# Domain experts, routing and routed blocks in one program, with routing in three batches

### Which function is being tuned?

```python
x = attention(q, k, v, proj)            # 2 x 8 heads, 768 rows, width 64, masked by hash bucket
p = domain_probs / (domain_probs.sum(-1, keepdims=True) + 1e-9)
x = sum(p[:, e:e+1] * (np.maximum(x @ w1[e], 0) @ w2[e]) for e in range(4))       # F = 1024
noisy = x @ w_gate + np.log1p(np.exp(x @ w_noise)) * noise                        # 8 experts
top2 = np.argpartition(-noisy, 2, axis=1)[:, :2]
w = softmax_of(noisy at top2)
for e in range(8):
    for k in range(2):
        mask = top2[:, k] == e
        out[mask] += w[mask, k, None] * (np.maximum(x[mask] @ w1b[e], 0) @ w2b[e])
```

### Which lines change?

Domain experts, routing and blocks become one program, `mixtures`, with all buffers at fixed addresses. In the last domain expert, routing of token groups 0 and 1 is a batch each, and groups 2 and 3 are the third. Each expert has a region of 1536 rows in `xs` (8 x 1536 rows of 2 KB, all of them zeroed in six stores of 4 MB during the domain experts), so that a row's place does not need the other experts' counts. A table maps blocks to regions. Blocks 0 and 1 are always expert 0's and stand ahead of the loop. The zeroing stores of attention are gone, and its `bits` step stands earlier in VectorE's order.

```diff
-SLOTS = (PAIRED + E2 * (P - 1)) // P
+SLOTS = 32
-    xs = nc.dram_tensor("sorted_x", ((SLOTS + 1) * P, DM), F32).ap()
+    xs = nc.dram_tensor("sorted_x", (E2 * ROWS, DM), F32).ap()
 # attention, sync
-                sp.dma_start(cleared[:, bass.ds(pr * per_pair, per_pair), :], zero...).then_inc(xs_cleared, 16)
+            sp.wait_ge(qk_split, 2 * HEADS)
+            sp.wait_ge(misc_filled, prep_index(PAIRS - 1, 1, 0, 5) + 1)
             sp.dma_start(unit.w1raw[:], unit.w1v[0, 0]).then_inc(unit.w1_loaded, 16)
 # attention, vector
+                    if early is not None and early[1][0] == "prep" and early[1][2] >= 4:
+                        bits(parity(early[1], s), early[1][2], early[0])
                     for b in range(2):
                         low(n, b, s // 3 % 2, i)
 # mixtures, sync
+            def clear(part):
+                sp.dma_start(cleared[:, bass.ds(part * 4, 4), :],
+                             zero[:].unsqueeze(1).to_broadcast([P, 4, 2048])).then_inc(xs_cleared, 16)
...
+            sp.wait_ge(y_ready, HT * G_ALL)
+            sp.wait_ge(waits_ready, 1)
+            counts = [sp.value_load(wait_for[0][0:1, g - 1:g], min_val=16, max_val=112) for g in range(1, TG)]
+            for g in range(1, TG):
+                sp.wait_ge(scattered[g], counts[g - 1])
+            sp.wait_ge(scattered[0], 16 + 96)
+            sp.dma_start(xrow[:], xs[0:P, :]).then_inc(x_loaded, 16)
 # mixtures, gpsimd
+            pool.wait_ge(place_ready, 1)
+            scatter(0)
+            pool.wait_ge(place_ready, 2)
+            scatter(1)
+            pool.wait_ge(h_ready, FC * G_ALL)
+            pool.wait_ge(raw_first[1], 32)
+            split(e2h, e2l, slice(4096, 6144), raw[1], 6)
+            pool.wait_ge(place_ready, 3)
+            scatter(2)
+            scatter(3)
...
+            turn(1, 1)
 # mixtures, tensor, end of the last domain expert
+                for r in range(2):
+                    G, g = LAST + r + 1, GROUPS - 2 + r
+                    for fc in range(FC):
+                        hidden_part(G, g, fc)
+                        if fc == 0 and r == 1:
+                            rank(0)
+                        if fc >= 1:
+                            logits(r, fc - 1)
+                        turn(r, fc)
+                    pe.wait_ge(h_lo, (G - 1) * FC + FC)
+                    for tile in range(HT):
+                        for n in range(3):
+                            out_third(G - 1, g - 1, tile, n)
+                            if (tile, n) == (0, 1):
+                                logits(r, KC - 1)
+                            if (tile, n) == (0, 2):
+                                turn_back(r)
+                G, g = G_ALL - 1, GROUPS - 1
+                pe.wait_ge(h_lo, G * FC + FC)
+                for tile in range(HT):
+                    for n in range(3):
+                        out_third(G, g, tile, n)
+                        if (tile, n) == (0, 1):
+                            rank(1)
+                            turn(2, 0)
+                        if (tile, n) == (1, 0):
+                            logits(2, 0)
+                            turn(2, 1)
...
+                turn(3, 0)
+                turn(3, 1)
+                logits(2, 3)
+                turn(3, 2)
+                turn(3, 3)
+                logits(3, 0)
+                turn_back(2)
+                for c in range(1, KC):
+                    logits(3, c)
+                turn_back(3)
+                rank(2)
 # mixtures, tensor, blocks
+            turn_x(0)
+            expert_hidden(0)
+            turn_h(0)
+            expert_out(0)
+            turn_x(1)
+            expert_hidden(1)
+            turn_x(2)
+            turn_h(1)
+            pe.wait_ge(tables_ready, 1)
 # mixtures, vector, last domain groups
+                for r in range(2):
+                    G, g = LAST + r + 1, GROUPS - 2 + r
+                    for fc in range(FC):
+                        low(G, g, fc)
+                        if fc == 0 and r == 1:
+                            find_places(0)
+                        x_low(r, fc)
+                    gather(e, G - 1, g - 1, 0)
+                    take_parts(r, 0)
+                    noisy(r)
+                    gather(e, G - 1, g - 1, 1)
+                    choose(r)
+                    gather(e, G - 1, g - 1, 2)
+                G, g = G_ALL - 1, GROUPS - 1
+                find_places(1)
+                set_waits(0)
...
+                take_parts(3, HT)
+                noisy(2)
+                choose(2)
+                find_places(2)
...
+            set_waits(1)
+            slot_x_low(0)
+            make_tables()
```

More of the change, by code:

```diff
@@ L23 @@
 PAIRS = HEADS // 2
+assert D == 64 and QT == 6
 STEPS = 2 * QT
@@ L38, with __init__, at, stack @@
 TINY = 1e-9
+ROWS = B * S
+SPAN = 65536 // 4
 SMALL = float(2.0 ** -126)
 N_CONST = 20
+class Map:
+    def __init__(self, nc):
+        self.nc = nc
+        self.base = (nc.sbuf_base + 31) // 32 * 32
+        self.small = 24 * 1024
+        self.chunk = self.small + 8000
+        self.raw1 = self.chunk + 7680
+        self.raw0 = self.raw1 + 8192
+        self.weights = self.raw0 + 8192
+        self.x = self.weights + 49152
+        self.h = self.x + 49152
+        self.second = self.h + 24576
+        self.end = self.second + 32768 + 512
+        assert self.base + self.end <= nc.sbuf_top
+        self.taken = {}
+    def at(self, name, shape, dt, offset):
+        return self.nc.alloc_sbuf_tensor_at(name, shape, dt, offset=self.base + offset)
+    def stack(self, start, stop, prefix=""):
+        at = [start]
+        def take(name, shape, dt=F32):
+            size = 4
+            for n in shape[1:]:
+                size *= n
+            offset = at[0]
+            at[0] += (size + 31) // 32 * 32
+            assert at[0] <= stop, (name, at[0], stop)
+            return self.at(prefix + name, shape, dt, offset)
+        return take
 def f(ap):
@@ L81, with attention @@
 COPIES = 6
-def attention(nc, q, k, v, proj, xh, xl, ident, one, acc, xs, ys, unit):
+def attention(nc, q, k, v, proj, xh, xl, ident, one, acc, unit, m):
     ctx = ExitStack()
     with ctx:
-        def sb(name, shape, dt=F32):
-            return ctx.enter_context(nc.sbuf_tensor(name, shape, dt))
+        first = m.stack(m.weights + 16384, m.x)
+        second = m.stack(m.h, m.end)
+        rows = m.stack(m.raw0, m.weights)
+        scaled = m.stack(m.chunk, m.raw1 - 4096)
         def ps(name, shape):
@@ L117, in attention @@
[L117 to L128, removed]
+        qkraw = [rows(f"qkraw{j}", [P, 2, QT, D]) for j in range(2)]
@@ new lines, in attention @@
+        cat = [m.at(f"cat{j}", [P, 2, QT, 2 * D], F32, m.raw1 - 4096 + 6144 * j) for j in range(2)]
+        qT, kN, k2, qmask, kmask = ([first(f"{name}{j}", [P, S], F32R) for j in range(2)]
+                                    for name in ("qT", "kN", "k2", "qmask", "kmask"))
+        pj = rows("pj", [P, 4, P], F32R)
+        bitsT = [second(f"bitsT{j}", [P, S]) for j in range(2)]
+        vraw = [(first, second)[j](f"vraw{j}", [P, QT, D]) for j in range(2)]
+        vcat = [second(f"vcat{j}", [P, QT, 2 * D], F32R) for j in range(2)]
@@ L726, in experts, with mixtures @@
-def experts(nc, tag, w1, probs_in, unit, routing, gates, xh, xl, acc, one):
-    E = w1.shape[0]
+def mixtures(nc, unit, m, acc, xh, xl, ident, one, small, probs_in, n_experts, w_gate, w_noise, noise, w1b, w2b,
+             xs, ys, out):
+    E, G_ALL = n_experts, n_experts * 2 * TG
+    GROUPS = 2 * TG
+    FK = F // P
+    LAST = G_ALL - 3
+    BATCHES = ((0, HT), (HT, HT), (2 * HT, 2 * HT))
     ctx = ExitStack()
     with ctx:
-        def sb(name, shape, dt=F32):
-            return ctx.enter_context(nc.sbuf_tensor(f"{tag}_{name}", shape, dt))
@@ L753, in experts @@
[L753 to L761, removed]
+        w1h = [unit.w1h, m.at("m1_w1h1", [P, KC, FH], F32R, m.second)]
+        w1l = [unit.w1l, m.at("m1_w1l1", [P, KC, FH], F32R, m.second + 8192)]
+        w2h, w2l = ([m.at(f"m1_w2{c}{j}", [P, FC, DM], F32R, (m.weights, m.second)[j] + 16384 + 8192 * n)
+                     for j in range(2)] for n, c in enumerate("hl"))
@@ new lines, in mixtures @@
+        hh, hl = ([m.at(f"m1_h{c}{j}", [P, FC, HALF], F32R, m.h + 6144 * (2 * j + n)) for j in range(2)]
+                  for n, c in enumerate("hl"))
+        zero = m.at("zero", [P, 2048], F32, m.weights + 32768)
+        given = m.stack(m.chunk, m.raw1)
+        praw = given("m1_praw", [P, TT * E])
+        total, safe, inv = (given(f"m1_{n}", [P, TT]) for n in ("total", "safe", "inv"))
+        wraw = given("rt_wraw", [P, KC, 2 * E2])
+        gates = small("m1_gates", [P, TT * E])
+        nz = small("rt_nz", [P, TT, E2])
@@ new lines, in mixtures @@
+        wcat = small("rt_wcat", [P, KC, 4 * E2], F32R)
+        lower = small("rt_lower", [P, P])
+        ones = small("rt_ones", [P, P])
+        count = small("rt_count", [P, SLOTS + 8])
```

(251 more changed lines are left out.)

1156 lines of the change are left out of this document (493 added, 663 removed).

### Where does the old version spend its time?

The page is one execution under the profiler, slowest core; times in us unless marked ns, Lnnn a source line. Parts: engine busy times, 40 slices in busy tenths (PEclk is TensorE's granted clock), DMA queues, the critical chain, the costliest instruction groups (busy, mean ns, idle before and its releaser), DMA issues. The chain is left out here.

```text
span 1321.6 us, 19756 instructions
## 1 busy us (share of the span) xinstructions
PE 1181.9 (89%) x6228; PEld 1039.9 (79%) x6229; DVE 529.8 (40%) x1111; ACT 414.9 (31%) x848; POOL 599.8 (45%) x297
## 2 busy tenths in 40 slices
PE   5999999997899999999999999950599999999991
PEld 4888888886799999999999999840488888888871
DVE  6999999993322222222222222254011111111112
ACT  3888888882111111111111111030122322322222
POOL 4344555445322222222222200055899696996823
PEclk9999999997899999999999999985699999999996
DMA  4444444451111000010010000033354333442335
GB/s 115 119 101 114 122 122 121 104 162 65 64 32 33 32 32 33 32 32 32 32 34 0 0 1 0 0 128 135 112 175 139 131 145 133 138 172 103 125 114 198
DMA packets 56295, 115.07 MB, mean 87 GB/s; under 512 B 6848, under 2 KB 22976, under 8 KB 56256
## 3 DMA queue, kind: packets, MB, share of 16 engines
q1 hardware_dynamic: 40768, 65.27, 16.8%
q0 software_dynamic: 11456, 41.95, 9.2%
q10 hardware_dynamic: 4032, 7.34, 1.5%
HBM read 73.77 MB, written 27.00 MB: 76 GB/s over the span
## 5 line engine op out<-in xcount | busy, mean ns | idle before, releaser
L858 ACT ACTIVATE m_hh<-m_psH 128x384 fp32r<-128x384 f32 x128 | 63.0, 492 | 468.0 <-PE m_psH L819 468.0
L884 DVE SCALAR_TENSOR_TENSOR m_hl<-m_psH,m_hh 128x384 fp32r<-128x384 f32 x128 | 71.3, 558 | 206.6 <-ACT m_hh L858 206.6
L896 DVE SCALAR_TENSOR_TENSOR acc<-m_psY,gates,acc 128x512 f32<-128x512 f32 x84 | 63.1, 751 | 165.4 <-PE m_psY L834 165.4
L49 POOL TENSOR_TENSOR m_w1h<-m_w1raw,one 128x2048 fp32r<-128x2048 f32 x8 | 28.8, 3603 | 203.6 <-PE m_psH L819 203.6
L819 PE MATMUL m_psH<-xh,m_w1h 128*128 128x384 f32 x512 | 111.9, 341 | 10.4 <-DVE m_hl L884 5.9
L819 PE MATMUL m_psH<-xh,m_w1l 128*128 128x384 f32 x512 | 110.9, 339 | 0.0
L819 PE MATMUL m_psH<-xl,m_w1h 128*128 128x384 f32 x512 | 110.8, 339 | 0.0
L834 PE MATMUL m_psY<-m_w2l,m_hh 128*128 128x512 f32 x384 | 105.2, 395 | 0.0
L834 PE MATMUL m_psY<-m_w2h,m_hl 128*128 128x512 f32 x384 | 105.2, 395 | 0.0
L834 PE MATMUL m_psY<-m_w2h,m_hh 128*128 128x512 f32 x384 | 105.1, 395 | 0.0
L819 PEld LDWEIGHTS m_psH<-xh,m_w1h 128*128 128x128 f32 x512 | 92.9, 192 | 13.7 <-DVE m_hl L884 6.2
(11 more groups left out here) (229 smaller groups left out, 2353.8 us busy)
## 6 DMA issues: line engine op xcount, KB each, us to landing
m_raw<-in_moe_w POOLq DMA_DIRECT2D x28, 1024.0 KB, 5.5
sorted_x<-xl SPq DMA_DIRECT2D x8, 1024.0 KB, 5.7
m_w1raw<-in_moe_w SPq DMA_DIRECT2D x8, 1024.0 KB, 4.9
m_space<-in_moe_w SPq DMA_DIRECT2D x8, 1024.0 KB, 5.5
sl_xrow<-sorted_x SPq DMA_DIRECT2D x29, 256.0 KB, 2.7
sorted_y<-sl_y ACTq DMA_DIRECT2D x28, 256.0 KB, 2.0
k<-kN SPq DMA_DIRECT2D x32, 192.0 KB
m_raw<-in_moe_w SPq DMA_DIRECT2D x4, 1024.0 KB, 5.4
```

Of the source, the lines that this page charges most:

```text
L49: return pool.tensor_tensor(dst, src, ones_like(one, src), ALU.mult)
L858: act.activation(hh[g % 2][:, fc, :], psH[fc % 2][:, 0:HALF], ACT.Relu).then_inc(h_hi, 1)
L884: dve.scalar_tensor_tensor(hl[g % 2][:, fc, :], psH[fc % 2][:, 0:HALF], 0.0, f(hh[g % 2][:, fc, :]), ALU.max, ALU.subtract).then_inc(h_lo, 1)
L896: dve.scalar_tensor_tensor(acc[:, T, :], psY[t][:], gates[:, bass.ds(T * E + e, 1)], acc[:, T, :], ALU.mult, ALU.add).then_inc(y_used, 1)
```

### What were the times without the change?

| | before |
|---|---|
| time, median of 3 (lowest to highest) | 1318.86 us (1317.77 to 1320.75) |
| profiled execution, time / span | 1323.16 / 1321.6 us |
| TensorE matmul busy | 1181.9 us, 89% |
| VectorE / ScalarE / GpSimd busy | 529.8 / 414.9 / 599.8 us |
| mean granted TensorE clock | 0.956 of full speed |
| HBM read / written | 73.77 / 27.00 MB |

### What happened to the run time?

New time over old: 0.9658, so faster.

| | before | after |
|---|---|---|
| time, median of 4 (lowest to highest) | 1318.67 us (1317.77 to 1320.75) | 1274.18 us (1272.09 to 1276.18) |
| ratio | | 0.9658, 95% interval 0.964 to 0.9677 |
| span of the profiled execution | 1321.6 us | 1270.9 us |
| mean granted TensorE clock | 0.956 | 0.972 |

The kernel is 44.5 us faster.

What follows compares the result with a forecast made beforehand. The bound was the 78 us stretch without domain or expert matmuls on TensorE. It becomes 34 us (20 left, 11 moved work, 3 waits): 44 less, minus 4 for lost block overlap, is 40 us less: 1278 us, range 1264 to 1294.

Steps and rivals of the forecast that it cites:

- The stretch without domain or expert matmuls: 78 us to 20 us: Between last domain and first expert matmul: 5 us logits, 9 choice, 2 ranking, 2.5 places, 1.5 split remain.
- The domain stage grows by 14 us (11 of moved work, 3 of waits): Domain matmuls: routing moved between them adds 11 us of TensorE work and 3 us of waits on VectorE.
- move nothing: Clearing (zeroing) stores, now 25 MB: claimed to have no effect on the time.
- Attention doesn't change: Attention, ahead of the domain stage: the forecast's sum has no term for it.
- The first two blocks without overlap, 4 us: Start of the expert blocks: the first two no longer overlap each other, costing about 4 us.
- The clock falls in the short gap as in the long one and comes back at the same cost: TensorE's clock around the gap before the experts: drops and returns at the same cost as before.
- The way to a slower kernel: VectorE's chains and 4 MB clearing stores delay groups and weights; domain stage grows over 40 us, about 1325 us; slower 0.03.

### Why was the prediction right, and which of its steps were not?

The prediction was 1278 us (1264 to 1294); measured were 1274.18 us. The main cause of the gain is the one it named: routing, and the wait for its stores, left the stretch in which TensorE had neither domain nor expert matmuls, and that stretch shrank from 78.2 to 19.5 us. That the sum came so near was luck, as errors of both signs cancelled: against the forecast the domain stage was 17.5 us shorter and attention some 5 us, and the routed blocks took 17 us longer.

- **The stretch without domain or expert matmuls: 78 us to 20 us.** Right: 19.5 us. Its parts were off by 2 us at most: 6.6 us to the last logits (5 forecast), 7.1 us for the third batch's choice (9), 3.2 us of ranking (2), 2.6 us for places and the first block's split (4). Two runs took the causes out one at a time, both in a kernel in which `order_rows`, a chain of small VectorE steps that the fourth point tells of, has a better place, and which takes 1258.59 us. With all three batches of routing behind the last domain matmul it took 1293.41 us, 35 us more; part of that is the price of three batches in a row, which took 64 us to the last places where one batch of all tokens had taken 39. With block 0 made to wait for all 24 stores it took 1305.18 us, 47 us more, of which the wait for the stores is 21 us and the rest VectorE steps that came to stand beside GpSimd's splits.
- **The domain stage grows by 14 us (11 of moved work, 3 of waits).** The size of the moved work was right: the domain matmuls ended 10.7 us sooner with nothing interleaved. The 3 us of waits did not come: the trace has none among the domain matmuls. But the stage became 3.5 us shorter, since two things that weren't in the sum gave time back. Before, TensorE stood still for 5.87 us, and then ran below its full clock, because two of the four VectorE steps that work out the domain weights were slow beside GpSimd's first splits: `safe` took 4.53 us and the two-input `gates` 3.30 us. After, GpSimd waited for weights, whose load stood behind a 4 MB zeroing store, just then, and the four steps took 0.17 to 0.23 us each. From the first domain matmul to the first output matmul it took 27.1 us before and 18.3 us after, 8.8 us less. So the step that the zeroing stores "move nothing" missed too: by the trace they shifted GpSimd's splits, to the kernel's gain; no run tested that alone. And a domain group took 16.55 us in place of 16.73, all of it in the output matmuls, about 5 us over the stage; why was not tried. The rows of the first of the two, before and after:

```profile
328.66 4.58 POOL L796 TENSOR_TENSOR m_w1l<-m_w1raw,m_w1h 128x2048 fp32r<-128x2048 f32 x1
328.75 4.53 DVE L873 TENSOR_SCALAR m_safe<-m_total 128x12 f32<-128x12 f32 x1
...
333.57 3.30 DVE L877 TENSOR_TENSOR gates<-m_praw,m_inv 128x48 f32<-128x48 f32 x1
...
337.51 1.65 PE L819 MATMUL m_psH<-xh,m_w1h 128*128 128x384 f32 x4 [5.87 <-DVE m_hl L884]
```

```profile
318.63 0.17 DVE L1448 TENSOR_SCALAR m_safe<-m_total 128x12 f32<-128x12 f32 x1
...
319.10 0.21 DVE L1452 TENSOR_TENSOR m_gates<-m_praw,m_inv 128x48 f32<-128x48 f32 x1
...
324.44 3.60 POOL L91 TENSOR_TENSOR m_w1h<-m_w1raw,one 128x2048 fp32r<-128x2048 f32 x1 [7.18 <-DMA m_w1raw<-in_moe_w]
```

- **Attention doesn't change** (the sum has no term for it). Missed. The `bits` step's new place took 14 of TensorE's waits away, 14.9 us in all, and brought smaller ones; alone in the kernel before it gave 5.1 us (1314.11 beside 1319.23 us). The zeroing stores' leaving attention did nothing that can be measured, as forecast: with them moved as well the kernel took 1313.97 us.
- **The first two blocks without overlap, 4 us, as the whole cost of the blocks' start.** This step failed by most. The lost overlap was about as forecast: from the first to the fourth turning of a block's rows the time grew by 4.8 us, but the stage grew by 21.1 us. The step counted TensorE's order and not where `order_rows`, 17 small steps of VectorE, had been put: ahead of the next block's split, while GpSimd split weights. Six steps took 1.45 to 5.04 us, TensorE waited 14.28 us, and its clock was at 0.55 behind that: the next turning of rows, which comes each 12.3 us elsewhere, came after 29.3. With `order_rows` moved to where GpSimd issued stores, its steps took 0.14 to 0.36 us and the kernel 1258.59 us, some 16 us less.
- **The clock falls in the short gap as in the long one and comes back at the same cost.** Right. In both kernels TensorE's granted clock is 0.50 ahead of the first expert matmul, and the matmuls run at the low rate for the first 5.3 us of that block (940.8 to 946.1 us before, 869.0 to 874.3 us after).
- **The way to a slower kernel** (the last groups and weights held up by VectorE's chains and the 4 MB stores) did not come about: the stores landed in 16.2 us each, and the trace after has no wait of TensorE from the first domain matmul to the last.

That such steps last until GpSimd's operation ends fits what the Trainium skill states in "SBUF — State Buffer", section "Who interferes with whom": a VectorE instruction with two SBUF inputs contends with a GpSimd instruction that reads SBUF, and the contention is an exclusive lock on ports that the two share. This case's trace agrees for the two-input steps: 4.62 us beside a GpSimd operation of 4.61 us, and 0.17 us for a step of its kind without one. Two of the six slow steps are recorded 0.44 and 0.48 us ahead of the GpSimd operation with which they end, so their starts do not tell which engine came first. By the same section a step with one SBUF input is held only in a mode that uses both ports; the `safe` step of 4.53 us has one input, and no run here shows which mode it was in.

### What carries over to other kernels?

Once a chain of small VectorE steps has to run, place it by what GpSimd does at that time: beside large GpSimd operations on SBUF a step with two SBUF inputs can cost as much as the operation it meets, 4 us for 0.2, and the next one of the chain can meet the next operation. Such a chain off the critical path becomes part of it when it stands ahead of an instruction that the critical engine waits for. When time is moved under another engine's work, check also what the shift brings into collision: delaying the first block by 22 us here cost 47.

### What did the runs show of the hardware?

- Each of six GpSimd operations of 3.6 to 4.6 us caught one two-input VectorE step on SBUF, so that a chain of 17 small steps took 26 us beside them, and 4 us (0.14 to 0.36 us a step) beside indirect stores, which did not hold it. A split step of VectorE with one input in PSUM, the low part of a block's rows, was not held: it took 0.69 us at 895.2 us, inside a GpSimd operation that ran from 894.9 to 898.5.
- Two steps with a single SBUF input were held as well: `safe` (128x12) took 4.53 us, and a step of 128x33 took 3.19 us, up to the end of a GpSimd operation, when block 0 waited for all stores (0.32 us in the kernel after).
- With waits between short bursts TensorE's granted clock was 0.56 to 0.59 of full over the 69 us that hold the routing alone, and 1.00 from 800 to 850 us of the kernel after, where the first two batches' matmuls stood between domain matmuls. So interleaving saved waits and also the low clock.
- TensorE's domain output matmuls came each 227 ns in the kernel after (0.907 us for four) and each 233 ns before (0.933 us), with the same shapes at full clock, while the hidden ones kept 173 ns. The buffers' addresses differ; no run here tells whether that is the reason.
